# Seven-product pairs: the second token group's differences move from GpSimd to VectorE, two operations per pair, and the early pairs' extra splits are dealt out one per block

## What was changed

GpSimd keeps only the first group's differences, then runs its weight sums one after the other. The ten operations of the second group's differences are done by VectorE, two behind each of the steps q = 2 to 6, after that step's last split. The first use of them, the splits of differences 0 and 1 of group 1, moves from the end of q = 5 to the end of q = 6. In q = 0 and 1 the extra splits (the weights of q = 2 and 3, their sums, the first group's four differences, the second half of q = 1's weights), which stood together behind the last block, stand one behind each block on ScalarE and VectorE.

```diff
-            def token_differences(g):
-                near, far = slice(g * GRP, g * GRP + HALF), slice(g * GRP + HALF, (g + 1) * GRP)
+            def token_differences():
+                near, far = slice(0, HALF), slice(HALF, GRP)
...
-            token_differences(0)
-            weight_sums(2)
-            weight_sums(3)
-            weight_sums(4)
-            pool.wait_ge(s_tlo, 4)
-            pool.wait_ge(s_ol1, n_slot + 1)
-            token_differences(1)
-            for q in range(5, NPG + 4):
+            token_differences()
+            for q in range(2, NPG + 4):
                 weight_sums(q)
...
             def differences_hi(g, k):
-                act.wait_ge(s_tr, 10 * g + (3, 7, 8, 10)[k])
-                if g:
-                    if k < 2:
-                        act.wait_ge(s_tr, 18)
-                    else:
-                        act.wait_ge(s_p, 7 * (NPG - 3) + 4)
+                act.wait_ge(s_tr, 10 * g + (3, 8, 8, 10)[k])
+                if g and k >= 2:
+                    act.wait_ge(s_p, 7 * (NPG - 3) + 4)
...
+            def later_differences(q):
+                near, far = slice(GRP, GRP + HALF), slice(GRP + HALF, 2 * GRP)
+                hi, lo = x_hi[:, :, :].bitcast(F32), x_lo[:, :, :].bitcast(F32)
+                t1, t2, t3, t4 = (differences[:, k, :, :] for k in range(4))
+                up, down = slice(0, 2), slice(2, 4)
+                if q == 2:
+                    dve.wait_ge(s_tlo, 4)
+                    dve.tensor_tensor(t1, hi[:, up, far], hi[:, up, near], ALU.subtract).then_inc(s_tr, 1)
+                    dve.tensor_tensor(t3, lo[:, up, far], lo[:, up, near], ALU.subtract).then_inc(s_tr, 1)
+                elif q == 3:
+                    dve.wait_ge(s_tr, 12)
+                    dve.tensor_tensor(t1, t1, t3, ALU.add).then_inc(s_tr, 1)
+                    dve.wait_ge(s_tr, 13)
+                    dve.tensor_tensor(t2, hi[:, down, far], t1, ALU.subtract).then_inc(s_tr, 1)
...
+                elif q == 6:
+                    dve.wait_ge(s_tr, 18)
+                    dve.tensor_tensor(t4, hi[:, down, near], t2, ALU.subtract).then_inc(s_tr, 1)
+                    dve.wait_ge(s_tr, 19)
+                    dve.tensor_tensor(t4, t4, lo[:, down, near], ALU.add).then_inc(s_tr, 1)
...
                 if q < 2:
                     gate_product(q, 0)
                     if q:
-                        split_lo(q, 1)
+                        gated_lo(0, 3)
+                        split_lo(2, 0)
                     gate_product(q, 1)
                     gated_lo(q, 0)
+                    if q:
+                        sums_lo(2)
+                    else:
+                        differences_lo(0, 0)
                     gate_product(q, 2)
                     gated_lo(q, 1)
+                    if q:
+                        differences_lo(0, 3)
+                    else:
+                        differences_lo(0, 1)
                     gate_product(q, 3)
                     gated_lo(q, 2)
-                    split_lo(q + 2, 0)
-                    gated_lo(q, 3)
-                    sums_lo(q + 2)
-                    differences_lo(0, 2 * q)
-                    differences_lo(0, 2 * q + 1)
+                    if q:
+                        gated_lo(1, 3)
+                        split_lo(1, 1)
+                        split_lo(3, 0)
+                        sums_lo(3)
+                    else:
+                        differences_lo(0, 2)
...
                     if q + 2 < NQ:
                         sums_lo(q + 2)
-                    if q == 5:
+                    if q < NPG - 1:
+                        later_differences(q)
+                    if q == 6:
                         differences_lo(1, 0)
                         differences_lo(1, 1)
```

More of the change, by code:

```diff
@@ L529, in token_differences @@
                 up, down = slice(0, 2), slice(2, 4)
-                before = 10 * g
                 pool.tensor_tensor(t1, hi[:, up, far], hi[:, up, near], ALU.subtract).then_inc(s_tr, 1)
                 pool.tensor_tensor(t3, lo[:, up, far], lo[:, up, near], ALU.subtract).then_inc(s_tr, 1)
-                pool.wait_ge(s_tr, before + 2)
+                pool.wait_ge(s_tr, 2)
                 pool.tensor_tensor(t1, t1, t3, ALU.add).then_inc(s_tr, 1)
-                pool.wait_ge(s_tr, before + 3)
+                pool.wait_ge(s_tr, 3)
                 pool.tensor_tensor(t2, hi[:, down, far], t1, ALU.subtract).then_inc(s_tr, 1)
@@ L538, in token_differences @@
                 pool.tensor_tensor(t4, lo[:, down, far], lo[:, up, far], ALU.subtract).then_inc(s_tr, 1)
-                pool.wait_ge(s_tr, before + 4)
+                pool.wait_ge(s_tr, 4)
                 pool.tensor_tensor(t2, t2, lo[:, down, far], ALU.add).then_inc(s_tr, 1)
-                pool.wait_ge(s_tr, before + 6)
+                pool.wait_ge(s_tr, 6)
                 pool.tensor_tensor(t3, t3, t4, ALU.add).then_inc(s_tr, 1)
-                pool.wait_ge(s_tr, before + 8)
+                pool.wait_ge(s_tr, 8)
                 pool.tensor_tensor(t4, hi[:, down, near], t2, ALU.subtract).then_inc(s_tr, 1)
-                pool.wait_ge(s_tr, before + 9)
+                pool.wait_ge(s_tr, 9)
                 pool.tensor_tensor(t4, t4, lo[:, down, near], ALU.add).then_inc(s_tr, 1)
@@ L771, in _ @@
                     if q:
-                        split_hi(q, 1)
+                        gated_hi(0, 3)
+                        split_hi(2, 0)
                     hinge(q, 1)
                     gated_hi(q, 0)
+                    if q:
+                        sums_hi(2)
+                    else:
+                        differences_hi(0, 0)
                     hinge(q, 2)
                     gated_hi(q, 1)
+                    if q:
+                        differences_hi(0, 3)
+                    else:
+                        differences_hi(0, 1)
                     hinge(q, 3)
                     gated_hi(q, 2)
[L779 to L783, removed]
+                    if q:
+                        gated_hi(1, 3)
+                        split_hi(1, 1)
+                        split_hi(3, 0)
+                        sums_hi(3)
+                    else:
+                        differences_hi(0, 2)
                 else:
@@ L1124, in differences_lo @@
                                   difference_place(x_hi, g, k).bitcast(F32), ALU.subtract).then_inc(s_tlo, 1)
+            def later_differences(q):
[12 more added lines that the diff above has]
+                    dve.tensor_tensor(t2, hi[:, down, far], t1, ALU.subtract).then_inc(s_tr, 1)
+                elif q == 4:
+                    dve.tensor_tensor(t3, hi[:, down, far], hi[:, up, far], ALU.subtract).then_inc(s_tr, 1)
+                    dve.tensor_tensor(t4, lo[:, down, far], lo[:, up, far], ALU.subtract).then_inc(s_tr, 1)
+                elif q == 5:
+                    dve.wait_ge(s_tr, 16)
+                    dve.tensor_tensor(t2, t2, lo[:, down, far], ALU.add).then_inc(s_tr, 1)
+                    dve.tensor_tensor(t3, t3, t4, ALU.add).then_inc(s_tr, 1)
+                elif q == 6:
[3 more added lines that the diff above has]
+                    dve.tensor_tensor(t4, t4, lo[:, down, near], ALU.add).then_inc(s_tr, 1)
             def add_snapshot(q, product, bank, shot, b):
```

## What the kernel has to compute

```
def _moe2_ref(x, w_in, w_out):          # x 1536 x 512, w_in 512 x 2048, w_out 2048 x 512
    h = x @ w_in
    relu6 = np.clip(h + 3.0, 0.0, 6.0)
    g = h * relu6 / 6.0
    return (g @ w_out).astype(np.float32)
```

## Where the time went without the edit

| what | value |
|---|---|
| time, median of 3 (range) | 482.75 us (481.77 to 483.51) |
| profiled execution, its own time / its span | 483.07 / 481.3 us |
| TensorE matmul busy | 462.8 us, 96% of the span |
| VectorE / ScalarE / GpSimd busy | 295.7 (61%) / 228.1 (47%) / 143.5 us (30%) |
| last layer's first matmul (q = 0) / first seven-product matmul (q = 2) | 210.12 / 240.10 us |
| GpSimd on the second group's differences (L531 to L546) | 240.95 to 262.89 us |
| granted TensorE clock 222 to 230 us, 262 to 268 us, 300 to 330 us | 0.79, 0.67, 1.00 |

### One profiled run, no edit

How to read it: one execution, slowest core, us unless ns; L and a number is a source line. 1 busy time by engine, 2 the same in 40 slices (tenths; PEclk the granted TensorE clock), 3 DMA queues, 4 the chain that set the end, 5 groups by cost and what they waited for, 6 DMA issues and landing times.

```text
span 481.3 us, 8306 instructions
## 1 busy us (share of the span) xinstructions
PE 462.8 (96%) x3032; PEld 422.8 (88%) x3033; DVE 295.7 (61%) x522; ACT 228.1 (47%) x420; POOL 143.5 (30%) x149
## 2 busy tenths in 40 slices
PE   8999999999999999997995999999999999999994
PEld 4878789999999999997894998899988998899983
DVE  7569786766666845357589644775576645574231
ACT  8455474245344244246453544565465644465230
POOL 4553710150009800204398222301245022200004
PEclk9999999999999999999999799999999999999999
DMA  8999797440292332420220220222126220000003
GB/s 259 325 317 309 254 291 265 169 137 1 89 348 89 138 125 94 168 87 4 85 87 1 87 88 2 88 89 87 36 75 199 87 85 3 2 0 2 0 1 131
DMA packets 39865, 56.60 MB, mean 118 GB/s; under 512 B 2578, under 2 KB 26003, under 8 KB 39827
## 3 DMA queue, kind: packets, MB, share of 16 engines
q1 hardware_dynamic: 31362, 46.27, 28.4%
q0 software_dynamic: 1920, 6.29, 3.9%
q10 hardware_dynamic: 6544, 3.54, 2.5%
HBM read 49.41 MB, written 6.29 MB: 116 GB/s over the span
## 4 chain that ended last, share of the span: by engine, by line
PE 79%; DVE 6%; issue 2%; POOL 1%; DMA 1%; ACT 0%; DVEq 0%; POOLq 0%; ACTq 0%
PE ps L1499 9%; PE ps L1500 8%; PE ps L1498 8%; PE ps L1461 7%; PE ps L1463 7%; PE ps L1462 7%; PE ps L1355 6%; PE ps L1357 6%; PE ps L1356 6%; PE ps L1384 5%; PE ps L1386 5%; PE ps L1385 5%; DVE h_lo L1142 2%; DVE w_lo L1114 1%; DMA rows<-x_scratch,ids 1%
## 5 line engine op out<-in xcount | busy, mean ns | idle before, releaser
L1499 PE MATMUL ps<-w_lo,h_hi 128*128 128x512 f32 x192 | 74.9, 390 | 0.0
L1498 PE MATMUL ps<-w_hi,h_hi 128*128 128x512 f32 x192 | 74.8, 390 | 0.0
L1500 PE MATMUL ps<-w_hi,h_lo 128*128 128x512 f32 x192 | 74.8, 389 | 0.0
L1129 DVE TENSOR_TENSOR stage<-ps,stage 128x384 f32<-128x384 f32 x42 | 23.4, 557 | 82.0 <-PE ps L1463 81.7
L1035 DVE TENSOR_TENSOR w_lo<-w_raw,w_hi 128x1024 fp32r<-128x1024 f32 x35 | 48.4, 1421 | 29.9 <-ACT w_hi L635 29.9
L518 POOL TENSOR_TENSOR sums<-w_raw 128x256 f32<-128x256 f32 x14 | 12.0, 859 | 176.3 <-DVE x_lo L1119 148.7
L735 ACT ACTIVATE stage<-ps 128x384 f32<-128x384 f32 x42 | 20.7, 492 | 90.9 <-PE ps L1463 87.9
L1355 PE MATMUL ps<-x_hi,w_hi 128*128 (+2 forms) x160 | 56.4, 352 | 3.2 <-DVE stage L1137 3.2
L1357 PE MATMUL ps<-x_hi,w_lo 128*128 (+2 forms) x160 | 55.4, 346 | 0.0
L1356 PE MATMUL ps<-x_lo,w_hi 128*128 (+2 forms) x160 | 55.2, 345 | 0.0
L635 ACT ACTIVATE w_hi<-w_raw 128x1024 fp32r<-128x1024 f32 x35 | 35.3, 1052 | 23.8 <-PE ps L1386 20.5
(11 more groups left out here) (186 smaller groups left out, 1020.7 us busy)
## 6 DMA issues: line engine op xcount, KB each, us to landing
w_raw<-in_moe_w SPq DMA_DIRECT2D x32, 512.0 KB, 5.6
w_raw<-in_moe_w_in SPq DMA_DIRECT2D x16, 512.0 KB, 3.4
w_raw<-in_moe_w_out SPq DMA_DIRECT2D x16, 512.0 KB, 5.0
qk_in<-in_qk SPq DMA_DIRECT2D x16, 384.0 KB, 5.6
kv_in<-in_kv SPq DMA_DIRECT2D x15, 384.0 KB, 5.2
x_scratch<-stage ACTq DMA_DIRECT2D x16, 192.0 KB, 5.0
kv_in<-in_kv ACTq DMA_DIRECT2D x1, 384.0 KB, 2.9
mask<-powers SPq DMA_DIRECT2D x6, 64.0 KB, 4.8
```

What stands on the lines that cost most here:

```text
L1498: pe.matmul(o, gh, wh, start=(i == 0 and f == 0), stop=False)
L1499: pe.matmul(o, gh, wl, start=False, stop=False)
L1500: ins = pe.matmul(o, gl, wh, start=False, stop=(i == NPG - 1 and f == 1))
```

## Measured

The kernel now needs 2.8% less time.

The changed kernel takes 469.06 us (468.88 to 469.26), the kernel before 482.49 us beside it: a ratio of 0.9722 (95% interval 0.9704 to 0.9741), 13.4 us faster. The forecast was 470.1 us with a range of 468.0 to 474.0 us.

The account below looks back on a forecast made before the run. The prediction took TensorE to bound the last layer, with two stalls and low-clock stretches lying wholly on the path to the end. Its sum was 482.75 - 13.5 + 0.9 = 470.1 us, with a range of 468.0 to 474.0 us.

Parts of the forecast that it names:

- the wait of 3.23 us: Border of steps 0 and 1: TensorE idles 3.23 us because VectorE's lump of splits makes the gate product late; it goes.
- the one of 5.77 us in step 3: Step 3: TensorE idles 5.77 us as GpSimd makes the second group's differences and VectorE's operations beside it stretch; it goes.
- two operations in 4.22 us: Beside GpSimd's second-group differences, 240.95 to 262.89 us: two low-part subtractions on VectorE stretch to 4.22 us.
- The clock terms: Matmuls at a lower granted clock behind the two stalls: 1.65 us lost in step 1, 2.86 us in step 3.
- The 0.9 us that the forecast gave back: Step 1 (some 2.3 us of VectorE work per block against 2.1 us of matmuls) and step 6: about 0.9 us added.
- the 4.7 us that were read ahead: Step 6: two added difference operations with two splits as well take 4.7 us on VectorE and just fit.
- The way to a slower kernel: Five steps each pay VectorE 1.6 us late plus a 2.86 us clock dip, 22 us: about 491 us; slower: chance 0.03.
- the four terms: Both stalls and the slow matmuls behind them, on the path to the end: 3.23 + 1.65 + 5.77 + 2.86 = 13.5 us.

## Afterwards

### Why the prediction was right

The whole change was forecast at 470.1 us and took 469.06 us, with 482.49 us before it. The main cause: TensorE, which bounds the last layer, stood idle twice and ran at a low clock behind each wait, 13.5 us in all (3.23 + 1.65 and 5.77 + 2.86 us), and both waits are gone. The first came from a lump of splits on VectorE, the second and larger one from GpSimd's difference operations, which slowed VectorE beside them. The time fell by 13.4 us. That the two figures differ by only 0.1 us is in part luck: the 13.5 us are read from one execution of 483.07 us, while the median is 482.49, and read from start to start its stalls cost 13.9 us (below).

- **Two stalls, two causes.** The forecast took the wait of 3.23 us for the lump of splits on VectorE, and the one of 5.77 us in step 3 for GpSimd's differences. With only the splits dealt out the kernel took 478.45 us and kept a wait of 6.5 us in step 3; with only the differences moved it took 473.98 us and kept the 3.2 us in step 1. The parts alone give 4.3 and 8.8 us, where 4.9 and 8.6 were read from the trace before; each lies within the interval of its measurement.
- **Why step 3 stalled.** VectorE was not short of time: it got ten more operations and the stall went. In the run with only the splits dealt out, two VectorE operations with both inputs in SBUF, started while GpSimd ran an operation that reads SBUF, ended 0.42 us after GpSimd's and so took 2.2 us where they take 0.55 alone. The forecast had this stretching as read from the trace (two operations in 4.22 us), without a reason for it. With ten unused GpSimd subtractions put beside the changed kernel the time rose to 480.31 us, with an 8.9 us wait in step 3 (2.3 us of it for VectorE's own two difference operations, which then ran ahead of the awaited addition); with fills of the same region in their place, 23.9 us of GpSimd time, it was 471.37 us and VectorE kept its lengths. The difference of 8.9 us is what it costs that GpSimd's operations read SBUF and do not only write it. The Trainium skill (SBUF — State Buffer, Who interferes with whom) says that a DVE instruction with two SBUF inputs contends with a GpSimd instruction that reads SBUF and not with one that only writes it, and that one with at most one SBUF input does not; both runs agree with it, and so does the gate product with an input from PSUM, which kept its 0.54 us during a GpSimd subtraction.
- **The clock terms.** The forecast counted 1.65 and 2.86 us for matmuls that start every 0.32 us behind the waits, the lower level of 1.2 GHz, instead of every 0.175 us at 2.4 GHz. With 13 matmuls put into the wait of step 1 the block started no earlier, yet ran at full clock, and the time fell from 473.98 to 472.45 us: 1.5 us against the 1.65. The granted clock behind the wait was 0.51 of full speed without the 13 matmuls and 1.00 with them. The Trainium skill (TensorE: Matmul & The Clock Gate, Why this matters for your kernels) advises against long idle gaps between bursts of matmuls, since they bring throughput drops; this run agrees.
- **Which term was mis-sized.** The 0.9 us that the forecast gave back, for a block of step 1 whose VectorE work (2.3 us) is longer than its matmuls (2.1 us) and for step 6, came out as nothing: TensorE has no wait in the last layer of the changed kernel. In step 1 a block waits for the gate product of the block two before it, so a gate product may be late by part of a block: that of the second block ended at 224.8 us, and the fourth block began on time at 225.1 us. In step 6 VectorE ran without a gap into the next step (differences and splits took 5.2 us, against the 4.7 us that were read ahead), but the first addition of step 7 still came 15.54 us after that of step 6, the length of a step. Without that term the forecast would have been 469.2 us, against 469.06 measured.
- **Where the first stall lay.** The forecast put it at the border of steps 0 and 1. It lay two blocks later: the lump of step 0 ran until 225.5 us, the gate product of step 1's first block came behind it, and the third block of step 1, which writes the same bank, waited for it until 226.07 us (row of the kernel before below). The length, and so the sum, were the same.
- **The way to a slower kernel** was VectorE coming late to the next step in each of steps 2 to 6. The added pairs took 2.3 to 2.4 us beside GpSimd's weight sums (0.95 + 1.38 us in step 6) and left 2.6 to 2.9 us idle in steps 2 to 5, so it did not come near. Its size, VectorE 1.6 us late per step, does not come out of the forecast's own rows: with each of the two operations longer by 1.6 us, as in the 4.22 us for two that take 1.02 alone, the pair takes 5.55 us against 5.24 us idle, and VectorE is 0.3 us late.

Rows behind two of these points, first VectorE and TensorE in step 1 of the changed kernel, then VectorE in step 1 of the kernel before:

```profile
224.26 0.55 DVE L1165 SCALAR_TENSOR_TENSOR stage<-slot_work,ps 128x384 f32<-128x384 f32 x1
```

```profile
225.08 0.34 PE L1396 MATMUL ps<-x_hi,w_hi 128*128 128x384 f32 x1
```

```profile
225.47 0.54 DVE L1137 SCALAR_TENSOR_TENSOR stage<-in_lane,ps 128x384 f32<-128x384 f32 x1
```

The profiled executions differ by more than the four terms: the span fell from 481.3 to 467.1 us, by 14.2 us. TensorE's rows of the kernel before show where most of the other 0.7 us lie:

```profile
222.50 0.34 PE L1357 MATMUL ps<-x_hi,w_lo 128*128 128x384 f32 x1
...
258.59 0.34 PE L1463 MATMUL ps<-x_hi,x_lo 128*128 128x384 f32 x1
...
286.09 0.34 PE L1463 MATMUL ps<-x_hi,x_lo 128*128 128x384 f32 x1
286.48 0.44 PE L1461 MATMUL ps<-x_hi,w_hi 128*128 128x384 f32 x1
286.76 0.33 PE L1462 MATMUL ps<-x_lo,w_hi 128*128 128x384 f32 x1
```

A matmul's row lasts 0.34 us although the next one starts after 0.175 us, and the idle time in brackets counts from the row's end. So each of the two waits cost 0.17 us more than its bracket says: from 222.50 to 226.07 us are 3.57 us, of which 3.40 are lost, and from 258.59 to 264.70 us 6.11 us, of which 5.94 are lost. With the slow matmuls that makes 13.85 us. Another 0.31 us went in step 4 (two matmuls start 0.39 and 0.28 us after the one before), a third small stop that the forecast did not have; the changed kernel has no such place. What stays open is why the kernel before stopped there.

### What to carry to other kernels

When an engine off the critical path slows down for a stretch, look at which other engine is running in the same microseconds and where both take their inputs from: here operations of 0.55 us took up to 2.2 us beside a GpSimd that reads SBUF, and 0.55 beside one that only writes it, and the cure was to give the work to the engine that was being held up. Count a stall of TensorE with the slow matmuls behind it, and check the slack of the engine that takes the work over at the one place in each step where its first result is due. Work that no block waits for goes behind each block in pieces shorter than a block's matmuls, not in one lump at the end of a step.

### What the runs showed of the hardware

A 22 us row of GpSimd subtractions on 768 columns stretched VectorE's operations with two SBUF inputs from 0.55 to as much as 2.2 us, from 1.23 to 2.9 and, for two of them, from 1.02 to 4.25 us; 24 us of GpSimd fills stretched none. A subtraction of two 768-column SBUF operands takes 0.95 us on VectorE and 1.85 us or more on GpSimd, so the ten difference operations cost VectorE about 12 us (2.36 us per pair), where they kept GpSimd busy beside it for 22 us. A wait of 1.28 us (with the fills) left the granted clock at full speed, waits of 3.2, 5.8, 6.5 and 8.9 us were each followed by a stretch at the lower level, half of full speed (0.50 or 0.51).
